# Gates of a gated recurrence in parts of 128, 128, 256 and 256 steps, spread over rounds 0 to 7

## The chip, the cores and the metric

The kernel runs on one core of a Trainium2 chip. The metric is the device time of one execution in microseconds.

## The reference

An mLSTM-like attention (batch 2, 8 heads, 768 steps, head size 40) feeds a soft mixture of experts and then a second, dense mixture:

```python
for t in range(S):                                 # attention: 16 (batch, head) pairs, S = 768
    m_new = np.maximum(f_gate[t] + m, i_gate[t])
    f_stab = np.exp(f_gate[t] + m - m_new); i_stab = np.exp(i_gate[t] - m_new); m = m_new
    C = f_stab * C + i_stab * outer(v[t], k[t]);   n = f_stab * n + i_stab * k[t]
    y[t] = sigmoid(o_gate[t]) * (C @ q[t]) / max(abs(n @ q[t]), 1)
x = y as 1536 rows of 320
logits = x @ phi                                   # 8 experts of 4 slots
slot_input = softmax(logits, 0).T @ x              # each expert: relu(s @ w1[e]) @ w2[e], F = 1024
x = softmax(logits, 1) @ slot_out
out = sum_e p[:, e] * (relu(x @ w1[e]) @ w2[e])    # second mixture, 4 experts over all 1536 rows
```

## The kernel before, in words

The attention is computed in six chunks of 128 steps (c), each in two rounds hf = 2c + b, one for each batch entry b: twelve rounds, 0 to 11. Inside a chunk the recurrence is a masked product of 128 by 128; between chunks a state is carried. All engines walk the same rounds, each through an order written out by hand, and meet at semaphores.

The **gates** come first. They are 16 rows (batch, head) of 768 steps. DVE makes the running maximum m by a scan (`maxima`, L682), the stabilised forget gates (`forget_gates`, L688), their sums within a chunk by a second scan (`gate_sums`, L696) and the key gates u (`key_gates`, L701). Before the change this is done in three parts: steps 0 to 127, 128 to 255, and 256 to 767 (`part`, L269). To go through TensorE at its fast type each gate is split into a high and a low piece: ScalarE writes the high ones (`gates_high`, L489), DVE the low ones (`gates_low`, L707, ends in `g_done`; `keys_low`, L712, ends in `gu_done`).

**GpSimd** turns the gates of a chunk into rows g_x, one for each head (`spread_rows`, L424, two buffers by hf % 2), masks the exponentials d_s (`affine_select`, L443) and makes the weighted keys kw_s (L455).

**TensorE** in round i: `exponents(i)` (L954, reads gu and g_x), `turn(i-3)` and `naturals(i-2)` (transposes of results), `spread(i)` (L967, decays for the state), `products(i-1)` (L989: probabilities by values, the state's update, the state by queries), `scores(i)` (L974), and in rounds 6 and 10 `logits` (L1043). `warm(n)` (L946) issues n matmuls whose result nobody reads. In rounds 0 and 1 four of them stand between exponents and products.

**ScalarE** in round hf: d_s from the exponents (`decays`, L522), e_t from the spread, x_t, th (from the chunk's nat_s), num_t. It also issues the loads of the chunks' queries and naturals (L559, L561).

**DVE** in round i: q_e (`query_decays`), `half_out(i-2)` (den, x_s), `new_state`, then `weights(i, 0)` and `(i, 1)` (pr_s, L787), `logits_out`. In round 0 the second part's low pieces and most of the third part's gates stand behind the weights (L810 to L815), in round 1 the third part's low pieces.

SP's queue loads the weights of the experts into a ring of five and two late buffers; the later ones wait for the attention's end (L381 to L396) and for experts that are done (L398 to L406).

## Time and profile before

| | us |
|---|---|
| median of 3 runs | 341.25 (340.77 to 341.33) |
| the profiled execution | 341.21 |
| its span | 339.5 |
| TensorE busy | 317.9 (94%) |
| DVE busy | 178.8 (53%) |
| ScalarE busy | 138.1 (41%) |
| GpSimd busy | 94.9 (28%) |

The page divides the span into 40 slices, names the chain of waits that ended last (71% of it on TensorE) and groups instructions by line. The attention lies in the first 93 us, the soft mixture up to about 131 us, the second mixture behind it. Round i begins where exponents(i) (L964) begins.

### The profile page before, as it was taken

What the parts mean: (1) busy time and instruction counts of PE and PEld (TensorE: products, weight loads), DVE (VectorE), ACT (ScalarE), POOL (GpSimd) and SP (SyncE); (2) the same over time, 40 slices, a digit from 0 to 9 for tenths busy, and PEclk for the clock granted to TensorE, in tenths of its full rate; (3) what the DMA queues carried; (4) which work ended last, traced back from release to release, by engine and by line L of the source; (5) the groups of instructions that cost most, each with busy time, mean ns of one, the idle gap of its engine ahead of it and who ended that gap; (6) DMA issues with size and microseconds to landing.
All of it is one profiled execution on the core that took longest, in us unless ns stands there. A gap on an engine that the chain in (4) does not pass through costs nothing.

```text
span 339.5 us, 6698 instructions
## 1 busy us (share of the span) xinstructions
PE 317.9 (94%) x2678; PEld 275.7 (81%) x2678; DVE 178.8 (53%) x346; ACT 138.1 (41%) x289; POOL 94.9 (28%) x108
## 2 busy tenths in 40 slices
PE   4649989998899999999999999999999999999995
PEld 4538867776764446999999999999999999999995
DVE  7996866766442216745353444354454454453533
ACT  5444464554221235444444354344344344322230
POOL 5375666451000005013424113324113334100000
PEclk9956999999999999999999999999999999999999
DMA  6999999998988999930000000000000000001102
GB/s 169 317 298 280 305 286 235 308 264 258 305 246 257 315 333 315 308 102 0 2 0 2 0 4 0 0 2 0 2 0 2 0 0 2 0 25 56 60 19 79
DMA packets 16791, 43.74 MB, mean 129 GB/s; under 512 B 1736, under 2 KB 7560, under 8 KB 16280
## 3 DMA queue, kind: packets, MB, share of 16 engines
q1 hardware_dynamic: 15784, 37.05, 37.0%
q10 hardware_dynamic: 976, 6.26, 6.3%
q8 instruction: 21, 0.34, 0.4%
q14 instruction: 10, 0.08, 0.1%
HBM read 41.34 MB, written 1.97 MB: 128 GB/s over the span
## 4 chain that ended last, share of the span: by engine, by line
PE 71%; DVE 3%; issue 1%; ACT 1%; DVEq 0%; ACTq 0%
PE psum L1211 17%; PE psum L1212 17%; PE psum L1213 16%; PE psum L1194 6%; PE psum L1123 3%; PE psum L1145 3%; PE psum L950 2%; PE psum L1178 1%; PE psum L1180 1%; PE psum L1137 1%; PE psum L1098 1%; DVE c_t L858 1%; PE psum L1183 0%; DVE acc L901 0%; PE psum L1001 0%
## 5 line engine op out<-in xcount | busy, mean ns | idle before, releaser
L1211 PE MATMUL psum<-w_hi,h_hi 128*128 128x320 f32 x384 | 119.9, 312 | 0.7 <-DVE h_lo L925 0.7
L925 DVE SCALAR_TENSOR_TENSOR h_lo<-psum,h_hi 128x512 fp32r<-128x512 f32 (+1 forms) x97 | 66.4, 685 | 102.2 <-ACT h_hi L643 102.2
L1212 PE MATMUL psum<-w_lo,h_hi 128*128 128x320 f32 x384 | 119.1, 310 | 0.0
L1213 PE MATMUL psum<-w_hi,h_lo 128*128 128x320 f32 x384 | 118.4, 308 | 0.0
L643 ACT ACTIVATE h_hi<-psum 128x512 fp32r<-128x512 f32 x96 | 57.3, 596 | 114.6 <-PE psum L1194 114.6
L1212 PEld LDWEIGHTS psum<-w_lo,h_hi 128*128 128x128 f32 x384 | 72.3, 188 | 3.7
L1211 PEld LDWEIGHTS psum<-w_hi,h_hi 128*128 128x128 f32 x384 | 72.2, 188 | 3.6 <-DVE h_lo L925 3.3
L1213 PEld LDWEIGHTS psum<-w_hi,h_lo 128*128 128x128 f32 x384 | 72.5, 189 | 0.0
L1194 PE MATMUL psum<-c_t,g_mix 128*128 128x512 f32 x96 | 37.9, 395 | 0.2 <-DVE g_mix L914 0.2
L471 POOL TENSOR_TENSOR w_lo<-ring,w_hi 128x320 fp32r<-128x320 f32 x24 | 21.1, 880 | 50.5 <-ACT w_hi L613 50.5
L465 POOL TENSOR_TENSOR w_lo<-ring,w_hi 128x512 fp32r<-128x512 f32 x12 | 15.3, 1298 | 62.2 <-ACT w_hi L590 62.2
L443 POOL TENSOR_SCALAR_AFFINE_SELECT d_s<-d_s 128x512 f32<-128x512 f32 x24 | 16.2, 695 | 20.7 <-ACT d_s L527 20.7
L950 PE MATMUL psum<-const_s 128*128 128x128 f32 x98 | 15.2, 304 | 4.2 <-DMA const_s<-in_const 4.2
L950 PEld LDWEIGHTS psum<-const_s 128*128 128x128 f32 x98 | 13.6, 213 | 6.0 <-DMA const_s<-in_const 4.2
L1194 PEld LDWEIGHTS psum<-c_t,g_mix 128*128 128x128 f32 x96 | 18.0, 188 | 0.5 <-DVE g_mix L914 0.4
L901 DVE SCALAR_TENSOR_TENSOR acc<-psum,p_n,acc 128x320 f32<-128x320 f32 x36 | 17.3, 544 | 0.9 <-PE psum L1213 0.9
L433 POOL TENSOR_TENSOR g_x<-g_r,const_s 48x512 fp32r<-48x512 f32 x12 | 15.9, 1329 | 5.6 <-DVE g_r L709 5.3
L527 ACT ACTIVATE d_s<-psum 128x512 f32<-128x512 f32 x24 | 13.9, 596 | 8.3 <-POOL kw_s L455 4.0
L1001 PE MATMUL psum<-pr_s,nat_s 128*41 128x128 f32 x192 | 13.8, 288 | 3.2 <-DVE pr_s L787 3.2
L795 DVE TENSOR_TENSOR q_e<-qk_s,e_t 104x512 f32<-104x512 f32 x10 | 8.7, 869 | 14.3 <-issue 11.2
L465 POOL TENSOR_TENSOR w1x_lo<-ring,w1x_hi 128x512 fp32r<-128x512 f32 x2 | 3.1, 1548 | 47.1 <-ACT w1x_hi L590 47.1
L787 DVE TENSOR_TENSOR pr_s<-psum,d_s 128x512 f32<-128x512 f32 x24 | 15.4, 685 | 1.4 <-PE psum L985 0.7
(153 smaller groups left out, 368.4 us busy)
## 6 DMA issues: line engine op xcount, KB each, us to landing
ring<-in_w2a SPq DMA_DIRECT2D x12, 640.0 KB, 22.4
ring<-in_w1a SPq DMA_DIRECT2D x6, 1024.0 KB, 22.2
ring<-in_w2b SPq DMA_DIRECT2D x8, 640.0 KB, 13.3
ring<-in_w1b SPq DMA_DIRECT2D x4, 1024.0 KB, 13.4
nat_s<-in_nat ACTq DMA_DIRECT2D x3, 968.0 KB, 11.3
qk_s<-in_qk_t ACTq DMA_DIRECT2D x8, 320.0 KB
late<-in_w2a SPq DMA_DIRECT2D x4, 640.0 KB, 15.3
late<-in_w1a SPq DMA_DIRECT2D x2, 1024.0 KB, 14.2
```

Of the source, the lines that this page charges most:

```text
L433: pool.tensor_tensor(g_x[0:48, hf % 2], g_r[0:48, P * c:P * c + P].unsqueeze(1).to_broadcast([48, 4, P]), own[0:48, 4 * b:4 * b + 4].unsqu ...
L443: pool.affine_select(out=d_s[:, a], in_=d_s[:, a], pattern=[[0, 4], [1, P]], compare_op=ALU.is_ge, fill=0.0, base=0, channel_multiplier=-1)\
L465: pool.tensor_tensor(low_part(hi, lo, k), w1_of(E1 + e)[0:kn, k, 512 * fb:512 * fb + 512], hi[0:kn, k, :], ALU.subtract).then_inc(done, 1)
L471: pool.tensor_tensor(w2_lo[:, f, :], w2_of(E1 + e)[:, f, :], w2_hi[:, f, :], ALU.subtract).then_inc(w2_lo_done, 1)
L643: act.activation(h_hi[:, i % HB], bank[i % 2][:], ACT.Relu).then_inc(hi_ready, 1)
L901: ins = dve.scalar_tensor_tensor(out=acc[:, t, :], in0=ps, scalar=p_n[:, t, e:e + 1], in1=acc[:, t, :], op0=ALU.mult, op1=ALU.add)
L925: dve.scalar_tensor_tensor(out=h_lo[:, i % HB, cols], in0=bank[i % 2][:, cols], scalar=0.0, in1=h_hi[:, i % HB, cols], op0=ALU.max, op1=AL ...
L950: pe.matmul(b[:, k], ident, const_s[:, k], start=True, stop=True)
L1194: pe.matmul(bank[i % 2][:], g_mix[:, e % 2, P * f:P * f + P], c_t[:, 512 * nb:512 * nb + 512], start=True, stop=True).then_inc(h_psum, 1)
L1211: pe.matmul(o, hi, w2_hi[:, f, :], start=(f == 0), stop=False)
L1212: pe.matmul(o, hi, w2_lo[:, f, :], start=False, stop=False)
L1213: ins = pe.matmul(o, lo, w2_hi[:, f, :], start=False, stop=(f == FT - 1))
```

## The change

The gates are cut into four parts, of 128, 128, 256 and 256 steps. Parts 0 and 1 are made ahead of round 0; `gates_low(1)` and `maxima(2)` follow the weights of round 0, `forget_gates(2)` those of round 1, `gate_sums(2)` those of round 2, `gates_low(2)` stands ahead of the weights of round 3; part 3 goes the same way over rounds 3, 4, 5 and 7. ScalarE's high pieces of parts 2 and 3 stand in rounds 3 and 6. The key gates are folded into `gate_sums`, the low pieces into one `gates_low` that writes the keys first. The sum scan restarts by being issued once for each 128 steps, in place of a mask row `cut`. The tiles are small and reused for each part; u_s and g_s lie in other tiles. Two memsets go from DVE to GpSimd, the constants' copy from DVE to ScalarE, and ScalarE fills the head rows of g_x, one half before and one after the first gates. GpSimd makes the g_x rows of both rounds of a chunk in the odd round ahead, behind the kw_s. Logits go ahead of the scores on TensorE and ahead of the weights on DVE. The warm matmuls of rounds 0 and 1 are 6 and 12 in place of 4 and 4.

```diff
-        part = [slice(0, P), slice(P, 2 * P), slice(2 * P, S)]
-        part_of = lambda c: min(c, 2)
+        part = [slice(0, P), slice(P, 2 * P), slice(2 * P, 4 * P), slice(4 * P, S)]
+        part_of = lambda c: (0, 1, 2, 2, 3, 3)[c]
+        wide = lambda p: part[p].stop - part[p].start
...
             for slot in range(2):
                 pool.memset(qk_s[slot][32:64, 0], 0.0).then_inc(pool_zero, 1)
+            pool.memset(u_s[64:96], 0.0).then_inc(u_zero, 1)
+            pool.memset(g_r[0:32].bitcast(F32), 0.0).then_inc(u_zero, 1)
             pool.wait_ge(pool_zero, 2)
-
+            pool.wait_ge(u_zero, 2)
             pool.wait_ge(const_two, 1)
-            pool.tensor_copy(g_x[64:P].rearrange("p b r t -> p (b r) t"),
-                             own[64:P].unsqueeze(2).to_broadcast([64, 8, P])).then_inc(heads_ready, 1)
-            pool.wait_ge(heads_ready, 2)
             def spread_rows(hf):
                 c, b = hf // 2, hf % 2
-                if b == 0 and c < 3:
-                    pool.wait_ge(g_done, c + 1)
+                if b == 0:
+                    pool.wait_ge(g_done, part_of(c) + 1)
+                pool.wait_ge(heads_ready, 2 * min(hf + 1, 2))
                 if hf >= 2:
                     pool.wait_ge(arg_ready, 2 * hf - 2)
...
                     pool.affine_select(out=d_s[:, a], in_=d_s[:, a], pattern=[[0, 4], [1, P]],
                                        compare_op=ALU.is_ge, fill=0.0, base=0, channel_multiplier=-1)\
                         .then_inc(masked, 1)
-                if hf + 2 < NHF:
-                    spread_rows(hf + 2)
                 if c < NC - 1:
                     if b == 0:
...
                         pool.tensor_tensor(kw_s[:, b, a], k_nat(c, b, a),
                                            d_s[:, a, :, P - 1:P].to_broadcast([P, 4, D]),
                                            ALU.mult).then_inc(kw_ready, 1)
+                if b == 1 and c < NC - 1:
+                    spread_rows(hf + 1)
+                    spread_rows(hf + 2)
             def w1_low(e, fb, done):
...
         @block.scalar
         def _(act):
             act.wait_ge(const_in, 16)
-            def parities(p):
-                n = part[p].stop - part[p].start
-                act.activation(gu[0:64, :, part[p]], mark[0:64].unsqueeze(2).to_broadcast([64, 2, n]),
+            act.activation(const_s[64:P, 2 * P:2 * P + 10], const_s[0:64, 2 * P:2 * P + 10], ACT.Copy)\
+                .then_inc(const_two, 1)
+
+            def parities(p0, p1):
+                n = P * (p1 - p0)
+                act.activation(gu[0:64, :, P * p0:P * p1], mark[0:64].unsqueeze(2).to_broadcast([64, 2, n]),
                                ACT.Copy).then_inc(gu_marks, 1)
+            def own_rows(b):
+                for rows in (slice(32, 64), slice(64, P)):
+                    act.activation(g_x[rows, b], own[rows, 4 * b:4 * b + 4].unsqueeze(2)
+                                   .to_broadcast([rows.stop - rows.start, 4, P]), ACT.Copy).then_inc(heads_ready, 1)
+
             def gates_high(p):
-                act.wait_ge(gcum_ready, p + 1)
-                act.activation(g_r[0:16, part[p]], g_cum[:, part[p]], ACT.Copy).then_inc(gr_hi, 1)
+                n = wide(p)
                 act.wait_ge(u_ready, p + 1)
                 for a in range(2):
-                    act.activation(gu[64:96, a, part[p]], u_s[64:96, part[p]], ACT.Copy,
+                    act.activation(gu[64:96, a, part[p]], u_s[64:96, 0:n], ACT.Copy,
                                    scale=mark[64:96, a:a + 1]).then_inc(gu_hi, 1)
-
-            parities(0)
-            act.activation(g_x[32:64].rearrange("p b r t -> p (b r) t"),
-                           own[32:64].unsqueeze(2).to_broadcast([32, 8, P]), ACT.Copy).then_inc(heads_ready, 1)
+                if p == 0:
+                    act.wait_ge(u_zero, 2)
+                act.wait_ge(gcum_ready, p + 1)
+                act.activation(g_r[0:16, part[p]], g_cum[:, 0:n], ACT.Copy).then_inc(gr_hi, 1)
+
+            parities(0, 1)
             act.wait_ge(const_two, 1)
+            own_rows(0)
             gates_high(0)
-            parities(1)
+            own_rows(1)
+            parities(1, 2)
             act.activation(marks[0:64], const_s[0:64, 2 * P + 10:CONST], ACT.Copy).then_inc(marks_ready, 1)
...
                     decays(hf, 1)
                     if hf == 0:
                         gates_high(1)
-                        parities(2)
-                    if hf == 1:
-                        gates_high(2)
+                        parities(2, NC)
                     if c >= 1:
-                        if hf == 2:
-                            act.wait_ge(gu_done, 6)
                         act.wait_ge(spread_ready, hf - 1)
                         if hf >= 3:
                             act.wait_ge(qe_ready, hf - 2)
                         act.activation(e_t[:], four(spread_b), ACT.Exp).then_inc(et_ready, 1)
                         act.activation(dec[:, c, 4 * b:4 * b + 4], four(spread_b)[:, :, P - 1], ACT.Exp)\
                             .then_inc(decay_done, 1)
+                if hf in (3, 6):
+                    gates_high(hf // 3 + 1)
                 if hf >= 3:
                     turned(hf - 3)
...
-            link(dve.memset(cut[:], 1.0))
-            link(dve.memset(cut[:, :, 0:1], 0.0))
-            dve.memset(u_s[64:96], 0.0)
-            dve.memset(g_r[0:32].bitcast(F32), 0.0)
-            link(dve.memset(g_s[:, 0:1], 0.0))
+            dve.memset(ones[:], 1.0)
+            link(dve.memset(m_s[:, 0:1], 0.0))
+            dve.memset(st_b[32:64, :], 0.0)
+            dve.memset(out_b[32:64, :], 0.0).then_inc(out_cleared, 1)
             dve.wait_ge(gates_in, 16)
...
             def gate_sums(p):
-                n = part[p].stop - part[p].start
-                dve.tensor_tensor_scan(g_cum[:, part[p]], cuts[:, 0:n], g_s[:, part[p]], 0.0,
-                                       ALU.mult, ALU.add).then_inc(gcum_ready, 1)
-
-            def key_gates(p):
+                n = wide(p)
+                for t in range(0, n, P):
+                    ins = dve.tensor_tensor_scan(g_cum[:, t:t + P], ones[:], g_s[:, t:t + P], 0.0,
+                                                 ALU.mult, ALU.add)
+                ins.then_inc(gcum_ready, 1)
                 dve.wait_ge(gcum_ready, p + 1)
                 dve.wait_ge(i_ready, p + 1)
-                dve.tensor_tensor(u_s[64:80, part[p]], i_s[:, part[p]], g_cum[:, part[p]], ALU.subtract)\
-                    .then_inc(u_ready, 1)
+                if p == 0:
+                    dve.wait_ge(u_zero, 2)
+                dve.tensor_tensor(u_s[64:80, 0:n], i_in[:, part[p]], g_cum[:, 0:n], ALU.subtract).then_inc(u_ready, 1)
             def gates_low(p):
-                dve.wait_ge(gr_hi, p + 1)
-                dve.tensor_tensor(g_r[32:48, part[p]], g_cum[:, part[p]], g_r[0:16, part[p]], ALU.subtract)\
-                    .then_inc(g_done, 1)
-
-            def keys_low(p):
+                n = wide(p)
                 for a in range(2):
                     dve.wait_ge(u_ready, p + 1)
                     dve.wait_ge(gu_hi, 2 * p + a + 1)
-                    dve.scalar_tensor_tensor(out=gu[96:P, a, part[p]], in0=u_s[64:96, part[p]],
+                    dve.scalar_tensor_tensor(out=gu[96:P, a, part[p]], in0=u_s[64:96, 0:n],
                                              scalar=mark[64:96, a:a + 1], in1=gu[64:96, a, part[p]],
                                              op0=ALU.mult, op1=ALU.subtract).then_inc(gu_done, 1)
+                dve.wait_ge(gr_hi, p + 1)
+                dve.tensor_tensor(g_r[32:48, part[p]], g_cum[:, 0:n], g_r[0:16, part[p]], ALU.subtract)\
+                    .then_inc(g_done, 1)
             maxima(0)
...
                     half_out(i - 2)
                 if i >= 2 and i % 2 == 0 and i // 2 < NC:
                     new_state(i // 2 - 1)
+                if i in (3, 7):
+                    gates_low((i + 5) // 4)
+                if i >= 6 and (i - 6) % 4 == 0 and i < NHF:
+                    logits_out((i - 6) // 4)
                 if i < NHF:
                     weights(i, 0)
                     weights(i, 1)
-                if i >= 6 and (i - 6) % 4 == 0:
-                    logits_out((i - 6) // 4)
                 if i == 0:
                     gates_low(1)
-                    keys_low(1)
-                    forget_gates(2)
-                    gate_sums(2)
-                    key_gates(2)
-                if i == 1:
-                    gates_low(2)
-                    keys_low(2)
+                if i in (0, 3):
+                    maxima(i // 3 + 2)
+                if i in (1, 4):
+                    forget_gates(i // 3 + 2)
+                if i in (2, 5):
+                    gate_sums(i // 3 + 2)
                 if i == 3:
                     shares()
...
                 if a == 0:
                     pe.wait_ge(gx_ready, hf + 1)
-                    if hf in (0, 2, 4):
-                        pe.wait_ge(heads_ready, 2)
-                        pe.wait_ge(gu_marks, hf // 2 + 1)
-                        pe.wait_ge(gu_done, hf + 2)
+                    if hf < 2:
+                        pe.wait_ge(heads_ready, 2 * hf + 2)
+                    if hf % 2 == 0:
+                        pe.wait_ge(gu_marks, min(c, 2) + 1)
+                        pe.wait_ge(gu_done, 2 * part_of(c) + 2)
                 if hf >= 1:
                     pe.wait_ge(d_ready, 2 * hf - 1 + a)
...
                 if 2 <= i < NHF:
                     spread(i)
                 if i < 2:
-                    warm(4)
+                    warm(6 + 6 * i)
                 if 1 <= i <= NHF:
                     products(i - 1)
+                if i >= 6 and i < NHF and (i - 6) % 4 == 0:
+                    logits((i - 6) // 4)
                 if i < NHF:
                     scores(i)
-                if i >= 6 and i < NHF and (i - 6) % 4 == 0:
-                    logits((i - 6) // 4)
                 if i >= NHF:
                     warm(4, arg_b[0])
             logits(NL - 1)
```

## Rows read from the trace of the kernel before

**Rows 1.** The page's 40 slices of 8.5 us: TensorE busy, granted TensorE clock, DMA, in tenths.

```profile
PE   4649989998899999999999999999999999999995
PEclk9956999999999999999999999999999999999999
DMA  6999999998988999930000000000000000001102
```

**Rows 2.** Windows: stretch, length, busy us (count) of PE, PEld, DVE, ACT, POOL, PEclk, DMA share, GB/s.

```profile
14.00:16.00 2.00, 0.32 (x6) 0.35 (x8) 1.90 (x5) 0.00 (x0) 0.07 (x1) 1.00 1.01 362
16.00:18.00 2.00, 0.75 (x14) 0.49 (x10) 1.97 (x3) 0.30 (x1) 2.00 (x3) 0.92 1.13 213
...
30.00:32.00 2.00, 2.00 (x17) 1.65 (x16) 1.46 (x4) 0.95 (x2) 0.00 (x0) 0.67 1.00 256
...
42.00:44.00 2.00, 1.15 (x5) 0.45 (x5) 1.93 (x5) 0.95 (x2) 0.88 (x2) 1.00 1.05 251
```

**Rows 3.** Timeline of TensorE: start, length (us), engine, line, operation, tiles, [idle before <-releaser].

```profile
8.40 0.71 PE L964 MATMUL psum<-g_x,gu 128*128 128x512 f32 x2 [0.62 <-DVE gu L716]
8.94 1.05 PE L950 MATMUL psum<-const_s 128*128 128x128 f32 x8
...
15.68 1.08 PE L1001 MATMUL psum<-pr_s,nat_s 128*41 128x128 f32 x16 [3.03 <-DVE pr_s L787]
...
26.99 1.94 PE L1001 MATMUL psum<-pr_s,nat_s 128*41 128x128 f32 x16
...
33.18 1.08 PE L1001 MATMUL psum<-pr_s,nat_s 128*41 128x128 f32 x16
```

**Rows 4.** The same timeline on DVE and GpSimd, 12 to 24 us.

```profile
12.94 1.27 DVE L684 TENSOR_TENSOR_SCAN m_s<-fi,m_s 16x512 f32<-16x512 f32 x1
...
17.08 1.36 POOL L455 TENSOR_TENSOR kw_s<-nat_s,d_s 128x160 f32<-128x160 f32 x2
...
21.64 1.35 DVE L704 TENSOR_TENSOR u_s<-i_s,g_cum 16x512 f32<-16x512 f32 x1
...
23.01 1.29 DVE L787 TENSOR_TENSOR pr_s<-psum,d_s 128x512 f32<-128x512 f32 x2
```

**Rows 5.** Groups by line, first 110 us: count, busy us, mean ns, idle before.

```profile
L787 DVE TENSOR_TENSOR pr_s<-psum,d_s 128x512 f32<-128x512 f32 x24 | 15.4, 685 | 1.4 <-PE psum L985 0.7 <-issue 0.5
...
L512 ACT ACTIVATE num_t<-psum 105x512 f32<-105x512 f32 x12 | 7.0, 579 | 2.3 <-PE psum L1019 2.3
```

**Rows 6.** Prices of gate work: groups by form, g_x rows (min/median/max ns), one timeline row.

```profile
L698 DVE TENSOR_TENSOR_SCAN g_cum<-cut,g_s 16x128 f32<-16x128 f32 x2 | 0.8, 411 | 0.1
...
L716 DVE SCALAR_TENSOR_TENSOR gu<-u_s,const_s,gu 32x512 fp32r<-32x512 f32 x2 | 1.4, 740 | 0.0
...
L709 DVE TENSOR_TENSOR g_r<-g_cum,g_r 16x512 fp32r<-16x512 f32 x1 | 0.7, 680 | 0.0
...
L433 POOL TENSOR_TENSOR g_x<-g_r,const_s x12: 1032/1340/1933, 7.0 to 69.5; 48x512 fp32r<-48x512 f32 x12
...
8.28 1.14 DVE L684 TENSOR_TENSOR_SCAN m_s<-fi,m_s 16x128 f32<-16x128 f32 x1
```

**Rows 7.** Timeline of TensorE: exponents(4) and exponents(8).

```profile
36.59 0.73 PE L964 MATMUL psum<-g_x,gu 128*128 128x512 f32 x2
...
60.68 0.73 PE L964 MATMUL psum<-g_x,gu 128*128 128x512 f32 x2
```

**Rows 8.** Timeline of DVE: the last x_s of half_out(1), then q_e(7) and that of half_out(5).

```profile
35.90 0.59 DVE L774 SCALAR_TENSOR_TENSOR x_s<-th,x_s 128x320 f32<-128x320 f32 x1
...
58.07 1.01 DVE L795 TENSOR_TENSOR q_e<-qk_s,e_t 104x512 f32<-104x512 f32 x1 [2.18 <-issue]
...
60.15 0.49 DVE L774 SCALAR_TENSOR_TENSOR x_s<-th,x_s 128x320 f32<-128x320 f32 x1
```

**Rows 9.** Waits, 0 to 110 us: who waited for whom, us in total, times, longest.

```profile
PE psum L1040 <- DVE l_q L780: 1.3, 2, 0.7
```

**Rows 10.** Timeline of ScalarE in round 4.

```profile
43.00 0.47 ACT L555 ACTIVATE th<-nat_s 128x320 f32<-128x320 f32 x1 [3.30 <-DMA nat_s<-in_nat]
```

More of the change, by code:

```diff
@@ L102, in mixture_kernel @@
         l_max = sb(att, "l_max", [P, NL])
+        with ExitStack() as gt:
+            kept_x = sb(gt, "kept_x", [P, 5, DM])
+            ones = sb(gt, "ones", [16, P])
+            m_s = sb(gt, "m_s", [16, 2 * P + 1])
+            g_cum = sb(gt, "g_cum", [16, 2 * P])
+            fi = sb(gt, "fi", [16, 2, S])
         x_s = sb(att, "x_s", [P, NT, DM])
@@ L136, in mixture_kernel @@
         u_ready = sem("u_ready")
+        u_zero = sem("u_zero")
         ident_in = sem("ident_in")
@@ L238, in mixture_kernel @@
         d_q = num_t[:, 0:3, :]
+        u_s = l_q[:, NL - 2:NL, :].rearrange("p q t -> p (q t)")
+        g_s = st_tmp[0:16].rearrange("p h d -> p (h d)")[:, 0:2 * P]
         token = lambda hf: (hf % 2) * NC + hf // 2
@@ L679, in _ @@
             f_in, i_in = fi[:, 0, :], fi[:, 1, :]
-            cuts = cut[:].rearrange("p c t -> p (c t)")
             def maxima(p):
-                first = GBIG if p == 0 else m_s[:, part[p].start - 1:part[p].start]
-                dve.tensor_tensor_scan(m_s[:, part[p]], f_in[:, part[p]], i_in[:, part[p]], first, ALU.add, ALU.max)\
-                    .then_inc(m_ready, 1)
-                dve.wait_ge(m_ready, p + 1)
-            def forget_gates(p):
-                now = slice(max(part[p].start, 1), part[p].stop)
-                last = slice(now.start - 1, now.stop - 1)
-                dve.tensor_tensor(i_s[:, part[p]], i_in[:, part[p]], m_s[:, part[p]], ALU.subtract)\
-                    .then_inc(i_ready, 1)
-                link(dve.tensor_tensor(g_s[:, now], f_in[:, now], m_s[:, last], ALU.add))
-                link(dve.tensor_tensor(g_s[:, now], g_s[:, now], m_s[:, now], ALU.subtract))
@@ L696, in gate_sums @@
-            def gate_sums(p):
-                n = part[p].stop - part[p].start
-                dve.tensor_tensor_scan(g_cum[:, part[p]], cuts[:, 0:n], g_s[:, part[p]], 0.0,
-                                       ALU.mult, ALU.add).then_inc(gcum_ready, 1)
-            def key_gates(p):
+                n = wide(p)
+                if p:
+                    link(dve.tensor_copy(m_s[:, 0:1], m_s[:, wide(p - 1):wide(p - 1) + 1]))
+                link(dve.tensor_tensor_scan(m_s[:, 1:n + 1], f_in[:, part[p]], i_in[:, part[p]],
+                                            m_s[:, 0:1] if p else GBIG, ALU.add, ALU.max))
@@ new lines, in maxima @@
+                dve.tensor_tensor(i_in[:, part[p]], i_in[:, part[p]], m_s[:, 1:n + 1], ALU.subtract)\
+                    .then_inc(i_ready, 1)
+            def forget_gates(p):
+                n = wide(p)
+                if p == 3:
+                    dve.wait_ge(state_ready, 2)
+                link(dve.tensor_tensor(g_s[:, 0:n], f_in[:, part[p]], m_s[:, 0:n], ALU.add))
+                link(dve.tensor_tensor(g_s[:, 0:n], g_s[:, 0:n], m_s[:, 1:n + 1], ALU.subtract))
+                if p == 0:
+                    link(dve.memset(g_s[:, 0:1], 0.0))
@@ L707, in gates_low @@
             def gates_low(p):
[L708 to L712 removed]
+                n = wide(p)
                 for a in range(2):
@@ L731, in _ @@
             gate_sums(1)
-            key_gates(1)
-            dve.memset(st_b[32:64, :], 0.0)
-            dve.memset(out_b[32:64, :], 0.0).then_inc(out_cleared, 1)
-            maxima(2)
             def shares():
```

14 lines of the change are left out of this document (2 added, 12 removed).

## The prediction

> **What bounds the kernel now.** Read in this order. First the page's slices: TensorE is busy nearly everywhere from the fifth slice on, and its granted clock is 1.0 except in slices three and four, the start of the attention, where it falls to half, that is from 2.4 to 1.2 GHz [rows 1]. Then the windows and TensorE's timeline of that stretch: TensorE works 0.32 us of the two from 14 to 16 us, and the mean clock of the windows (0.92 from 16 to 18, 0.67 from 30 to 32) puts the half clock from 17.8 to about 31.4 [rows 2]; products(0) waits 3.03 us for DVE and starts at 15.68, products(1) only at 26.99, products(2) at 33.18 [rows 3]. A round at full clock further on lasts 5.2 to 6.4 us, so the round between 15.68 and 26.99 has about 5 us too much. The other engines' timeline says why: DVE scans 512 columns of gates (12.94) before it weighs the first scores, and five 512-wide gate operations stand before the second weighting (23.01); GpSimd's kw_s starts at 17.08, behind the g_x row of round 2, which waits for the gates of chunk 1 [rows 4]. From round 3 on TensorE has the longest queue (exponents, turn, naturals, spread, products, scores, 5.2 us in a row). In the experts' part and the second mixture the chain of waits is TensorE throughout, and no weight's DMA is waited for. The DMA row is full to the eighteenth slice with one dent [rows 1], but what TensorE reads after the attention is released by TensorE's own progress and was never late; so an attention that ends X us earlier should end the kernel X us earlier, at least for X up to some 8 us.
>
> **The change, part by part.** I follow one time, the start of each round's products or exponents, against the old stamps. Unit prices: weighting one half 0.69, num_t 0.58 and e_t as much [rows 5], q_e with half_out 2.6, from 58.07 to 60.64 [rows 8], TensorE's matmuls by their timeline.
>
> *Up to the first exponents.* DVE drops two 0.7 us memsets (to GpSimd) and the copy of the constants (to ScalarE), GpSimd drops its cast of the head rows, ScalarE splits its own in two halves and takes the second after the gates. Old exponents(0) waited 0.62 us for the gu rows on DVE and began at 8.40 [rows 3]; now the keys are split before g_r, and the g_x row ends about 7.75. Gain 0.6; it would be none if ScalarE's longer list held d_s(0), and a loss of as much if each added half of the rows took a full 0.58.
>
> *Rounds 0 and 1.* The added warm matmuls cost time here: eight records (four matmuls) are 1.05 us [rows 3], so warm(6) is 1.6 and warm(12) 3.15. Scores(0) end at 11.0 as before, exponents(1) at 11.6, the filling at 14.75. Pr_s(0), no longer behind the 512-wide scan, is ready at 12.35: products(0) is bound by that filling, 14.75, 0.9 earlier than 15.68. After it 1.0 of products, 0.4 of update (kw_s(0) no longer queues behind a g_x row) and 1.1 of scores(1): 17.3, and pr_s(1) starts there instead of 23.01, since no gate work stands before it. GpSimd must do mask, kw and then two g_x rows in round 1 (rows of 1.03 to 1.93 [rows 6]); the first is ready at 17.0, just in time. Then exponents(2), naturals, spread (1.6): products(1) at 18.95 against 26.99, **8.0 earlier**.
>
> *Round 2.* Here DVE sets the pace: e_t(2) at 20.5 (ScalarE also issues two loads that wait for scores(1)), q_e and half_out 2.4 (beside less GpSimd work), th and num_t 1.0, naturals and spread 1.0, giving products(2) at 24.9 against 33.18, **8.3 earlier**. All of this assumes the full clock, as TensorE now has no idle stretch over 1 us before 28 us.
>
> *Wait in front of exponents(4).* The rows g_x of chunk 2 are made in round 3 and wait for g_done 3, which gates_low(2) gives only after half_out in round 3. In the old kernel these gates were long ready. There the last x_s of half_out ends at 36.49 and exponents(4) begins at 36.59; in round 7 it is 60.64 against 60.68 [rows 7, 8]. Now gates_low (two 32x256 and one 16x256) and a g_x row come in between. The 256-wide forms aren't in the trace: the bound above is 2.16 for three 512-wide ones (0.74, 0.74, 0.68 [rows 6]), the bound below 0.8, as if only the columns counted and the 512-wide rows stood beside GpSimd; I take 1.3, a little over half of the 512-wide, nearest to which the row of 0.68 stands. With 1.03 to 1.51 for the g_x row the wait is 1.9 to 3.7, taken 2.4, for TensorE has nothing to do: exponents stand first in its queue, and turn, naturals, products and scores of the round wait behind them. Exponents(4) at 30.7 against 36.59, **5.9 earlier**.
>
> *Rounds 4 to 6.* Gate work of maxima, forget_gates, gate_sums (an estimated 1.3, 0.9 and 1.3, half of the 512-wide rows with something for starting [rows 4]) stands at the end of DVE's rounds, where DVE then stood idle for 2.18 us in round 7 [rows 8]; cost nothing, or up to 1 us in a round whose gap is shorter. ScalarE's gates_high (1.3) in rounds 3 and 6 lies in its wait before th, 3.30 us in round 4 [rows 10]. The old round 5 lost time to the late DMA of nat_s: th waited until 43.00 [rows 10]. That load is issued in round 2 and moves with it, to about 36.0, 7.0 earlier; since the round was late by 2.4 anyway, little of that wait is left and 1 us is won back. Exponents(7): **6.9 earlier**.
>
> *Rounds 7 and 8.* Logits and logits_out ahead of scores and weights take away the 0.67 us that turn waited for l_q in round 7, and again in round 11 (1.3 in two waits [rows 9]); TensorE's sum stays. The weighting of that round starts 0.6 later, in time for its readers. But exponents(8) meets the second wait for gates_low(3) and the g_x row, 2.5 by the same rows. Exponents(8): **5.0 earlier**.
>
> *Rounds 8 to 12.* 0.67 once more, 0.4 since DVE's q_e and state no longer run beside a g_x row in even rounds, less 0.3 where in rounds 5 and 9 mask, kw and g_x row end at about the moment TensorE is free for the exponents. In sum **5.8 earlier** at the end of the attention, and as much at the end.
>
> The contention of DVE and GpSimd is plain in the rows: a 16x128 scan takes 0.41 alone and 1.14 beside GpSimd's g_x row [rows 6]. The Trainium skill, GPSIMD Engine Reference, section 8 (Key points), says that GpSimd shares its SBUF interfaces with VectorE and that instructions with two SBUF inputs contend; by that rule two g_x rows in one odd round hit DVE's gate pieces harder than one did, and the wait before exponents(8) would sit near its upper bound rather than at my value, 1 us more in the sum.
>
> **The sum.** The profiled execution took 341.21 us for a span of 339.5, and the median of the runs is 341.25, so they are the same. 341.2 - 8.3 + 2.4 - 1.0 + 2.5 - 0.67 - 0.67 - 0.4 + 0.3 = 335.4.
>
> **Rivals.** (1) *The two waits are hidden*: if DVE reaches gates_low before the masks and kw of GpSimd end, nothing stands before exponents(4) and (8). Then the nat_s landing (7.0 earlier) bounds the middle, 0.67, 0.67 and 0.1 follow: 332.8. For it: DVE's work before is faster without GpSimd beside it. Against: old half_out ended just at the exponents [rows 7, 8], so whatever follows it comes behind them. (2) *The clock still falls early*, so that the change doesn't do what it says: 13.6 us at half clock as before. TensorE has some 10 us of work at full clock in that stretch, of which 3.5 us of gaps absorb a part; about 4 more: 339.5. Against: TensorE is busy from 4 to 17 us now. (3) *The clock falls in a new wait*, which ends on the other side. The old fall came after 3.03 us without work, in a stretch in which TensorE worked 0.32 and then 0.75 of 2 us [rows 2, 3], while 0.85 us of idle from 42 to 44 left the clock at 1.0 [rows 2]; my waits of 2.4 and 2.5 lie between. If one of them brings a fall of the old length, TensorE, the bound of these rounds, loses up to half of 13.6, 6.8: 342.2. It decides from waits of about 3 us on. The Trainium skill, TensorE: Matmul & The Clock Gate, Part 1, speaks for this rival: it says the array's clock is halved when the engine has been idle and restored by activity.
>
> **How the numbers follow.** Forecast 0.57, with 334 to 337.5 as its own range (each wait 1.9 to 3.7, gate pieces hidden or 1 us). Rival 1 0.17, rival 2 0.12, rival 3 0.12; 0.02 for anything else. The range goes from 331.5 to 341.0: it takes in rival 1 and 2 and leaves out rival 3. A difference of 0.2% (0.7 us) is about what can be told from no change. Faster: forecast, rival 1 and most of rival 2, 0.82; same 0.06; slower 0.12.
>
> **What would show it.** Right: granted clock 1.0 from 16 to 32 us; products(1) near 19, products(2) near 25; exponents(4) and exponents(8) with 2 to 3 us of idle before them, released by GpSimd's g_x; no wait for l_q in rounds 7 and 11; everything after the attention shifted and unchanged. Wrong: a half clock anywhere after 8 us, exponents(4) with no wait, g_x in front of exponents in other rounds too (6, 10), or waits on DMA for nat_s or for weights that grow as the attention shrinks.

## The result and the profile after

| | before | after |
|---|---|---|
| median of 20 runs each, us | 341.29 | 339.22 |
| range of the runs, us | 340.53 to 344.53 | 338.16 to 340.96 |
| the profiled execution, us | 341.21 | 339.20 |
| its span, us | 339.5 | 337.4 |
| mean granted clock | 0.979 | 0.984 |

The ratio is 0.9919, 95% interval 0.9897 to 0.9942: 2.1 us faster where 5.8 were forecast. The runs after lie in two groups, nine at 338.2 to 338.8 with a mean clock of 0.988 to 0.990 and eleven at 339.2 to 341.0 with 0.982 to 0.985, so the granted clock is already a suspect. Medians below leave out an execution that is over 1.5% slower than the fastest of its kernel. First the page's slices after, TensorE, granted clock and DMA, as in [rows 1].

```profile
PE   4986997999999998999999999999999999999995
PEclk9997899799999999999999999999999999999999
DMA  6999999899989999980000000000000000001102
```

The half clock of slices three and four is gone; a shorter one has come in slices four and five, and another in the eighth. The windows of those stretches (columns as in [rows 2]) give lengths.

```profile
28.00:30.00 2.00, 0.30 (x6) 0.11 (x2) 1.87 (x6) 0.95 (x2) 0.00 (x0) 0.85 1.04 392
30.00:32.00 2.00, 0.89 (x2) 0.73 (x3) 1.96 (x4) 0.06 (x1) 1.98 (x2) 0.50 0.99 379
...
34.00:36.00 2.00, 2.00 (x17) 1.56 (x18) 1.25 (x5) 1.08 (x4) 0.93 (x3) 0.50 0.98 230
36.00:38.00 2.00, 2.00 (x44) 1.74 (x42) 1.61 (x5) 0.42 (x2) 0.00 (x0) 0.95 1.02 243
...
56.00:58.00 2.00, 0.51 (x10) 0.32 (x6) 1.91 (x5) 0.95 (x2) 0.33 (x1) 1.00 1.07 237
58.00:60.00 2.00, 1.24 (x9) 1.09 (x9) 0.91 (x2) 0.70 (x2) 1.73 (x3) 1.00 0.89 317
60.00:62.00 2.00, 2.00 (x16) 1.37 (x15) 0.37 (x1) 1.44 (x5) 2.00 (x4) 0.53 0.77 165
62.00:64.00 2.00, 2.00 (x36) 1.85 (x34) 1.86 (x6) 0.03 (x1) 0.04 (x1) 0.62 0.77 164
```

A mean of 0.85 over 2 us is 0.6 us at half clock. With that at each end, the first fall lasts from 29.4 to 36.2, some 6.8 us, and the second (1.9 and 1.5 us) from 60.1 to 63.5, some 3.4 us. TensorE's timeline shows what stands ahead of each (L972 is the exponents, L1009 the products, L1057 the logits).

```profile
14.97 1.08 PE L1009 MATMUL psum<-pr_s,nat_s 128*41 128x128 f32 x16
...
24.82 1.08 PE L1009 MATMUL psum<-pr_s,nat_s 128*41 128x128 f32 x16
...
31.11 1.22 PE L972 MATMUL psum<-g_x,gu 128*128 128x512 f32 x2 [2.81 <-POOL g_x L435]
...
34.33 1.93 PE L1009 MATMUL psum<-pr_s,nat_s 128*41 128x128 f32 x16
...
38.62 0.73 PE L972 MATMUL psum<-g_x,gu 128*128 128x512 f32 x2
...
48.98 1.26 PE L1057 MATMUL psum<-x_t,phi_s 128*32 128x128 f32 x24 [0.32 <-ACT x_t L534]
...
58.76 0.74 PE L972 MATMUL psum<-g_x,gu 128*128 128x512 f32 x2 [2.25 <-POOL g_x L435]
...
65.46 0.74 PE L972 MATMUL psum<-g_x,gu 128*128 128x512 f32 x2
```

Products(2) start at 24.82 against 33.18 [rows 3], 8.4 us earlier. Exponents(4) and (8) wait 2.81 and 2.25 us, and the first wait is itself the place where the clock falls; the second fall begins 1.4 us after its wait has ended. Products(3), in round 4, last 1.93 us in place of 1.08, as products(1) did in the old kernel [rows 3]. What TensorE waits for comes from the other engines.

```profile
28.63 0.87 DVE L727 SCALAR_TENSOR_TENSOR gu<-l_q,const_s,gu 32x256 fp32r<-32x256 f32 x2
...
29.53 0.41 DVE L731 TENSOR_TENSOR g_r<-g_cum,g_r 16x256 fp32r<-16x256 f32 x1
...
30.02 2.03 POOL L435 TENSOR_TENSOR g_x<-g_r,const_s 48x512 fp32r<-48x512 f32 x2 [2.67 <-DVE g_r L731]
```

The last x_s of half_out ends at 28.6, gates_low takes 1.3 us and one g_x row 1.02 (2.03 for two). Where the 8.4 us go is told by the starts of exponents(i) in both traces:

| round i | start before | start after | earlier | the round that follows lasts, before and after |
|---|---|---|---|---|
| 4 | 36.59 | 31.11 | 5.48 | 5.28, 7.51 |
| 5 | 41.87 | 38.62 | 3.25 | 6.49, 5.38 |
| 6 | 48.36 | 44.00 | 4.36 | 6.27, 7.26 |
| 7 | 54.63 | 51.26 | 3.37 | 6.05, 7.50 |
| 8 | 60.68 | 58.76 | 1.92 | 5.35, 6.70 |
| 9 | 66.03 | 65.46 | 0.57 | 5.70, 5.20 |
| last turn | 91.31 | 89.39 | 1.92 | |
| first of the second mixture | 133.77 | 131.86 | 1.91 | |

The two rounds at half clock, 4 and 8, lose 2.23 and 1.35 us; round 6 loses 0.99 at full clock. Of the 1.92 us left at the last turn only 0.57 stand in front of exponents(9); the other 1.35 are won behind it. Behind the attention nothing changes. A half clock after 8 us is what the prediction had named as a sign that it was wrong.

### The profile page after: what moved, and what is told of

It is laid out like the page before. It is cut to its first block, busy times and chain, and to the rows that moved or that the text cites. A ratio compares the mean times of both kernels' runs of the same rounds, so it can differ in the third digit from the quotient of the medians.

```text
span 337.4 us, 6766 instructions
## 1 busy us (share of the span) xinstructions
PE 319.5 (95%) x2698; PEld 278.4 (82%) x2698; DVE 178.6 (53%) x357; ACT 140.1 (42%) x296; POOL 92.1 (27%) x109
## 4 chain that ended last, share of the span: by engine, by line
PE 81%; DVE 6%; issue 4%; ACT 3%; POOL 1%; DMA 1%; ACTq 1%; SPq 0%; DVEq 0%; POOLq 0%
PE psum L1219 17%; PE psum L1220 17%; PE psum L1221 17%; PE psum L1202 6%; PE psum L957 4%; PE psum L1131 3%; PE psum L1153 3%; PE psum L1009 2%; ACT d_s L541 1%; PE psum L972 1%; PE psum L1027 1%; PE psum L993 1%; PE psum L1186 1%; DVE x_s L780 1%; PE psum L1188 1%
## 5 line engine op out<-in xcount | busy, mean ns | idle before, releaser
L932 DVE SCALAR_TENSOR_TENSOR h_lo<-psum,h_hi 128x512 fp32r<-128x512 f32 (+1 forms) x97 | 66.4, 685 | 102.3 <-ACT h_hi L655 102.2
L957 PE MATMUL psum<-const_s 128*128 128x128 f32 x118 | 17.6, 302 | 4.5 <-DMA const_s<-in_const 4.5
L957 PEld LDWEIGHTS psum<-const_s 128*128 128x128 f32 x118 | 16.0, 211 | 6.4 <-DMA const_s<-in_const 4.5
L435 POOL TENSOR_TENSOR g_x<-g_r,const_s 48x512 fp32r<-48x512 f32 x12 | 12.8, 1084 | 8.3 <-DVE g_r L731 4.9
L972 PE MATMUL psum<-g_x,gu 128*128 128x512 f32 x24 | 9.6, 484 | 5.6 <-POOL g_x L435 5.5
L625 ACT ACTIVATE w_hi<-ring 128x320 fp32r<-128x320 f32 x32 | 14.8, 463 | 0.0
```

The lines of the kernel that those rows point to most:

```text
L932: dve.scalar_tensor_tensor(out=h_lo[:, i % HB, cols], in0=bank[i % 2][:, cols], scalar=0.0, in1=h_hi[:, i % HB, cols], op0=ALU.max, op1=AL ...
L957: pe.matmul(b[:, k], ident, const_s[:, k], start=True, stop=True)
```

## The experiments

Theory: the two new waits bring a half clock that costs more than half of the missing time. Rivals: longer gate work or queues of the new order, transfers, or that the gain came from something other than the moved gates.

**fill_waits: the waits kept, TensorE kept busy in them.**

```diff
+                if i in (3, 7):
+                    pe.wait_ge(d_ready, 2 * i + 1)
+                    warm(9, arg_b[0])
                 if i >= NHF:
```

> The changed kernel with nine matmuls whose result nobody reads between scores(3) and exponents(4), and between scores(7) and exponents(8). Theory A (the two waits on g_x are real, and each also lets TensorE's clock fall; the falls cost 2.2 us in round 4 and 1.35 us in round 8): the waits stay (2.8 and 2.25 us, less what is filled), the granted clock stays at 1.0 behind them, rounds 4 and 8 last 5.3 us instead of 7.5 and 6.7, and the kernel takes about 335.7 us, 1% less than the changed one. Theory B (the clock's fall hides behind waits for DVE, ScalarE and the DMA of nat_s): rounds 4 and 8 stay within 0.5 us and the time stays near 339.

Measured: 336.98 us, ratio 0.9869 (0.9823 to 0.9915), where theory A had 335.7; the profiled execution took 336.8 for a span of 335.1. TensorE's timeline, and the windows of the first wait:

```profile
28.16 2.27 PE L957 MATMUL psum<-const_s 128*128 128x128 f32 x18
31.04 0.73 PE L972 MATMUL psum<-g_x,gu 128*128 128x512 f32 x2 [0.60 <-POOL g_x L435]
...
36.22 0.73 PE L972 MATMUL psum<-g_x,gu 128*128 128x512 f32 x2
...
42.78 0.73 PE L972 MATMUL psum<-g_x,gu 128*128 128x512 f32 x2 [0.29 <-POOL g_x L435]
...
49.77 0.73 PE L972 MATMUL psum<-g_x,gu 128*128 128x512 f32 x2
```
```profile
28.00:30.00 2.00, 2.00 (x22) 1.88 (x19) 1.88 (x5) 0.95 (x2) 0.05 (x1) 1.00 1.05 405
30.00:32.00 2.00, 1.40 (x10) 1.07 (x10) 1.96 (x4) 0.43 (x1) 1.98 (x2) 1.00 0.99 380
```

Exponents(4) start where they did (31.04 for 31.11), with the clock at 1.0 throughout; round 4 lasts 5.18 us and round 8 5.17. So the fall is made by TensorE's idleness in the wait. The gross cost of both falls is 3.9 us (7.51 - 5.18 and 6.70 - 5.17), but the last turn comes only 2.34 earlier: rounds 5 to 7, 20.14 us after, last 21.27 here. Round 5 alone takes 6.56 in place of 5.38, its end bound by DVE and by the pair of g_x rows (0.29 in front of exponents(6)). The intervals of this kernel and of the change overlap a little; the trace tells them apart, the times alone would not. Nor did the filling keep the clock up in every execution: three of six had a mean clock of 1.0 (336.6 to 337.0 us), the others 0.990 to 0.995.

**gates_earlier: the waits shortened.** forget, gate_sums and gates_high of parts 2 and 3 one round earlier where needed, and gates_low at the end of rounds 2 and 6.

```diff
-                if i in (3, 7):
-                    gates_low((i + 5) // 4)
...
+                if i in (2, 6):
+                    gates_low(i // 4 + 2)
```

> The changed kernel with the gates of part 2 one round earlier (forget_gates in round 0, gate_sums in 1, gates_high in 2, gates_low behind the weights of round 2) and gates_low(3) behind the weights of round 6. Theory A: no wait stands in front of exponents(4) and exponents(8), the clock stays at 1.0, and the time is that of rival 1 of the prediction, about 332.8 us. Theory B (the waits only stand in for another limit, the landing of nat_s or DVE's rounds): exponents(4) and (8) come no more than 1 us earlier than in the changed kernel and the time stays above 337.

Measured: 335.45 us, ratio 0.9811 (0.9769 to 0.9853), the lowest median of this study, but 2.6 us above theory A's 332.8. TensorE's timeline:

```profile
29.06 0.73 PE L972 MATMUL psum<-g_x,gu 128*128 128x512 f32 x2 [0.37 <-POOL g_x L435]
...
54.31 0.73 PE L972 MATMUL psum<-g_x,gu 128*128 128x512 f32 x2 [0.48 <-POOL g_x L435]
...
84.51 0.55 PE L1048 MATMUL psum<-const_s,x_s 128*128 128x128 f32 x3 [0.84 <-DVE x_s L780]
...
122.76 1.28 PE L1153 MATMUL psum<-ring,x_s 128*32 128x320 f32 x16 [1.36 <-DMA ring<-in_w2a]
...
128.76 0.50 PE L1202 MATMUL psum<-c_t,g_mix 128*128 128x512 f32 x1 [0.49 <-DVE g_mix L921]
```

The clock is 1.0 up to the end of the work. Waits of 0.4 to 0.5 us for a g_x row are left. The last turn comes 6.80 us earlier than in the kernel before, but the second mixture starts 5.01 earlier. The missing 1.8 us stand in the chain: experts' matmuls wait for a weight, for the first time, and so does ScalarE in the waits of 90 to 140 us:

```profile
ACT w_hi L625 <- DMA ring<-in_w2b: 1.7, 1, 1.7
```

**second_wait_gone: only gates_low(3) earlier,** at the end of round 6; gates_low(2) stays in round 3.

> The changed kernel with gates_low(3) behind the weights of round 6 in place of round 7, so that only the wait in front of exponents(8) goes. Theory A (waits and clock falls add up): the 2.25 us wait goes, the fall in round 8 with it (1.35 us), the first wait and its fall stay; some of it shows up as rounds that are bound by DVE or by the g_x rows, so 2.5 to 3.6 us less than the changed kernel, 335.6 to 336.7 us at the same state of the clock. Theory B (the end of the attention is bound elsewhere): under 1 us.

Measured: 338.11 us, ratio 0.9894 (0.986 to 0.9928); profiled 340.44. TensorE's timeline and the waits for DMA:

```profile
31.62 1.22 PE L974 MATMUL psum<-g_x,gu 128*128 128x512 f32 x2 [2.82 <-POOL g_x L435]
...
57.39 0.73 PE L974 MATMUL psum<-g_x,gu 128*128 128x512 f32 x2 [0.48 <-POOL g_x L435]
...
132.29 0.55 PE L1204 MATMUL psum<-c_t,g_mix 128*128 128x512 f32 x1 [1.83 <-DVE g_mix L923]
```
```profile
ACT w_hi L625 <- DMA ring<-in_w2b: 3.0, 1, 3.0
PE psum L1155 <- DMA ring<-in_w2a: 0.5, 1, 0.5
```

The wait of 2.82 brings its half clock (rounds 4 and 8 last 7.65 and 5.68 us), the wait of 0.48 none. Exponents(9) come 2.4 us earlier than in the changed kernel, the last turn 1.80 earlier (87.59), but the first matmul of the second mixture not at all (132.29), and the time is 1.1 us less where 2.5 to 3.6 were forecast. The weights were late here after an attention only 3.7 us shorter than before, and the wait of 1.83 us that this gave TensorE brought a half clock too, from about 132.6. The length of the attention alone doesn't set this: in fill_waits it was 4.3 us shorter and all of it arrived. What made the weights later in this execution is not shown.

**gates_later: the waits made longer.** gates_low(2) and (3) moved behind the weighting of rounds 3 and 7.

> The changed kernel with gates_low(2) and gates_low(3) behind the weights of rounds 3 and 7 in place of ahead of them: each wait in front of exponents(4) and (8) grows by the 1.29 us of the weights, to 4.1 and 3.5 us, and is long enough for longer falls of the clock. Theory A: 2.6 us for the waits and up to 3.4 us more of half clock, half of it lost, so 342 to 344 us, slower than the kernel before. Theory B (waits hidden behind the landing of nat_s and other limits): 339 to 340 us.

Measured: 343.11 us, ratio 1.0043 (1.0003 to 1.0083). TensorE's timeline, and the windows of the first fall:

```profile
32.18 1.13 PE L972 MATMUL psum<-g_x,gu 128*128 128x512 f32 x2 [4.00 <-POOL g_x L435]
...
60.95 1.22 PE L972 MATMUL psum<-g_x,gu 128*128 128x512 f32 x2 [3.91 <-POOL g_x L435]
...
68.63 0.73 PE L972 MATMUL psum<-g_x,gu 128*128 128x512 f32 x2
```
```profile
32.00:34.00 2.00, 1.82 (x7) 1.49 (x8) 1.93 (x4) 1.09 (x2) 1.92 (x3) 0.58 1.13 317
34.00:36.00 2.00, 2.00 (x15) 1.28 (x15) 0.86 (x3) 0.60 (x3) 1.38 (x4) 0.57 0.97 231
```

Each wait grows by 1.2 to 1.7 us and the time goes up by 3.9, as theory A said, but not by longer falls: the first lasts 3.4 us (32.3 to 35.7) behind the longer wait, where it was 6.8, and round 4 6.70 us for 7.51; the second lasts some 6.8 us (59.6 to 66.4), where it was 3.4, and round 8 7.68 for 6.70. In sum the half clock is as long as in the changed kernel, and the last turn comes 3.2 us later, of which the waits are 2.9. The same change, with its gates one step later, is slower than the kernel before, by 0.4% and barely beyond its interval: the rival on the other side lay that near.

**filling_of_four and filling_alone: is it the longer filling?** The first has warm(4) in the changed kernel, the second adds the longer filling to the kernel before.

```diff
-                    warm(6 + 6 * i)
+                    warm(4)
```
```diff
-                    warm(4)
+                    warm(6 + 6 * i)
```

> The changed kernel with four filling matmuls in rounds 0 and 1 as before, in place of six and twelve. If the added filling keeps the clock up: with less of it TensorE is idle for about 2 us around 13 to 15 us, the clock falls there as in the kernel before, and the time goes up by 2 to 4 us to about 342. If it does not matter: products(0) starts up to 1.5 us earlier, near 13.5, the clock stays and the time is 338 to 339.

> The kernel before with six and twelve filling matmuls in rounds 0 and 1 in place of four and four, and nothing else. If the filling by itself keeps the clock up, the stretch from 17.8 to 31.4 us at half clock goes and rounds 1 and 2 shorten by about 4 us: 337 us. If the early gain of the change was the order of DVE's and GpSimd's work, the clock still falls or its fall hides behind the gate work that DVE does until 23 us: within 1 us of 341.3.

Measured: 339.04 us (ratio 0.9927, 0.9892 to 0.9962) and 341.63 us (0.999, 0.9958 to 1.0022). Windows of the first, and under them of the second:

```profile
16.00:18.00 2.00, 0.34 (x1) 0.35 (x2) 1.97 (x4) 0.00 (x0) 2.00 (x4) 0.88 1.07 270
18.00:20.00 2.00, 2.00 (x7) 1.24 (x6) 1.06 (x1) 1.09 (x2) 1.62 (x3) 0.50 1.06 279
```
```profile
16.00:18.00 2.00, 0.66 (x13) 0.40 (x8) 1.97 (x4) 0.40 (x1) 2.00 (x3) 1.00 1.03 202
...
20.00:22.00 2.00, 1.15 (x3) 0.44 (x2) 1.97 (x2) 0.46 (x1) 2.00 (x2) 0.50 1.04 279
```

With four matmuls the profiled execution stood 2.38 us in front of exponents(2), and the clock fell there; four of its ten runs had a mean clock of 0.995 and took 338.4 to 338.7, so it doesn't always fall. In the median the filling changes nothing. Alone it only puts the old fall off from 17.8 to 20 us and makes it shorter; TensorE still waits for GpSimd's kw_s, and then for ScalarE's num_t, which stands behind gates_high and so behind DVE's 512-wide gates:

```profile
18.41 0.51 PE L1011 MATMUL psum<-nat_s,kw_s 128*40 128x41 f32 x16 [1.75 <-POOL kw_s L455]
...
25.28 0.96 PE L1030 MATMUL psum<-const_s,num_t 105*128 105x105 f32 x4 [4.13 <-ACT num_t L512]
```

So the gain up to products(2) is not that of the filling. It is that of the moved gates with the other moves made beside them (memsets, copies, the order on GpSimd), which no run takes apart.

**logits_first_alone: the order of logits in the kernel before.**

```diff
+                if i >= 6 and i < NHF and (i - 6) % 4 == 0:
+                    logits((i - 6) // 4)
                 if i < NHF:
                     scores(i)
-                if i >= 6 and i < NHF and (i - 6) % 4 == 0:
-                    logits((i - 6) // 4)
```

> The kernel before with the logits ahead of the scores and of the weights, and nothing else. By the prediction the two waits of 0.67 us for l_q go and nothing takes their place: 1.3 us less than before, about 339.9 us. Rival: scores, and with them the weighting of rounds 6 and 10, come 1 us later, and the exponentials of the next round wait for it: no change, 341.2.

Measured: 341.02 us, ratio 0.9964 (0.9924 to 1.0003): not told from no change by the times. In its trace both waits for l_q are gone, and rounds 7 and 11 last 5.18 and 6.38 us for 6.05 and 7.10, 0.87 and 0.72 less, where 0.67 each was forecast (round 11 up to the naturals of round 12). TensorE's last turn in this trace:

```profile
89.37 0.55 PE L1040 MATMUL psum<-const_s,x_s 128*128 128x128 f32 x3 [0.84 <-DVE x_s L774]
```

That is where it stands in the changed kernel (89.39), and this execution took 339.06 us. It had won 0.5 us up to exponents(7), by a half clock of some 10 us in place of 13.6, and 1.45 behind them. In these two traces, then, the order of logits alone wins as much at the last turn as the whole change, and of the 8.4 us of the early rounds nothing was left. The medians (341.02 and 339.22, with intervals that overlap) leave room for a small rest.

**earlier_rows_first and earlier_rows_first_only: the last of the wait.** In gates_earlier the exponents still wait 0.4 us for a g_x row. Both kernels make the first row of the odd round ahead of kw_s; the first also has ScalarE's gates_high behind x_t.

```diff
+                if b == 1 and c < NC - 1:
+                    spread_rows(hf + 1)
...
                 if b == 1 and c < NC - 1:
-                    spread_rows(hf + 1)
                     spread_rows(hf + 2)
```

> gates_earlier with GpSimd making the first g_x row of an odd round ahead of the kw_s (the second stays behind them), and with ScalarE's gates_high behind x_t. In gates_earlier exponents 4, 6 and 8 still waited 0.37, 0.29 and 0.48 us for g_x and the logits of round 6 waited 0.32 us for x_t. These four waits go, so the attention ends 1.0 to 1.5 us earlier. If the kernel's end is then bound by the landing of the last weights, as the wait of 1.36 us for w2a of expert 7 in gates_earlier says, the whole takes the same 335.4 us and that wait grows to about 2.5 us; if it isn't, 334.2 us.

> gates_earlier with the first g_x row of each odd round ahead of the kw_s, and ScalarE's gates_high where gates_earlier has it. Theory A (the g_x rows behind the kw_s are what exponents 4, 6 and 8 wait for, 1.1 us in sum): these waits go, exponents(9) comes 1 us earlier, the whole 0 to 1 us earlier since the weights' landing bounds it. Theory B (the order on GpSimd only shifts the wait to the kw_s and to d_s): exponents(9) within 0.3 us.

Measured: 336.4 us (0.9825, 0.9775 to 0.9875) and 336.64 us (0.9832, 0.9762 to 0.9902), neither told from gates_earlier. The wait for g_x at exponents(4) and (8) is gone, but the turn of round 3 waits instead; TensorE's timeline of earlier_rows_first:

```profile
23.42 0.55 PE L1049 MATMUL psum<-const_s,x_s 128*128 128x128 f32 x3 [0.97 <-DVE x_s L781]
```

Two falls of some 3.4 us follow in this execution, from 25.5 and from 39.1, and its last turn comes at 86.86, 2.4 us later than in gates_earlier, where 1.0 to 1.5 earlier was forecast; all the 4.5 us by which it is ahead of the kernel before arrive at the second mixture. In the other kernel that wait was 2.55 us at 24.53, and its profiled clock fell for 13.7 us (338.1 us); the run of the same kernel with the clock at 1.0 took 334.0.

**earlier_loads_swapped and earlier_one_load_less: the late weights.** The first issues w1 and w2 of expert 7 ahead of those of expert 8 (the first of the second mixture). The second leaves out the load of w2 of expert 7, so that its output differs.

```diff
-            for n in range(LATE + 2, E1 + 1):
-                sp.wait_ge(l1_psum, before(n) + 1)
-                load_w1(n)
             for n in range(LATE + 2, NW):
-                if n > E1:
-                    sp.wait_ge(l1_psum, before(n) + 1)
-                    load_w1(n)
+                sp.wait_ge(l1_psum, before(n) + 1)
+                load_w1(n)
                 sp.wait_ge(l2_done, before(n) + 1)
```

> gates_earlier with the loads after the attention in the order w1 and w2 of expert 7, then w1 and w2 of the first expert of the second mixture (before: w1, w1, w2, w2). The wait of 1.36 us for w2a of expert 7 goes, since 1.25 MB less lie ahead of it. If all that counts is the sum of bytes that must land before the second mixture, the wait comes back at w1b or w2b (1.7 us at w2b in gates_earlier) and the time stays within 0.5 us of 335.4; if only the order counted, 1.4 us less, 334.0 us.

> gates_earlier without the load of w2 of expert 7 (1.25 MB); expert 7 reads the w2 of expert 0 that still lies in that ring slot, so its output is another. Theory A (in gates_earlier the landing of the last weights bounds the end of the soft mixture: the attention ended 4.9 us earlier than in the changed kernel and the kernel only 3.1): the waits for w2a (1.36) and w2b go and the second mixture starts 42.5 us after the last turn as in the other kernels, 1.8 us earlier: about 333.6 us by the median, 334.3 for a run like the profiled one. Theory B (something else took the 1.8 us): no change, 335.4.

Measured: 337.58 us (0.9868, 0.9808 to 0.9928) and 336.98 us (0.9821, 0.9756 to 0.9886). The profiled execution of the first had the shortest span of all that were profiled, 332.7 us: last turn at 84.19, second mixture at 127.19, so 6.6 of the 7.1 us won in the attention arrived, and the chain no longer waits for w2a. What is left among the waits of 90 to 140 us is one:

```profile
ACT w_hi L598 <- DMA ring<-in_w1b: 1.4, 1, 1.4
```

So in that execution the order counted, and not only the sum of bytes. But its other runs took 335.6 to 339.3 us with mean clocks down to 0.989, and the intervals of this kernel and of gates_earlier overlap: the times don't tell which is better. The second can't decide: its profiled execution had a half clock in the attention, which ended only 2.8 us earlier than before (last turn at 88.48), and no weight was waited for. Whether removing a load would bring back the 1.8 us remains open.

**high_behind_turn: round 6.** fill_waits, with ScalarE's gates_high behind x_t.

```diff
-                if hf in (3, 6):
-                    gates_high(hf // 3 + 1)
                 if hf >= 3:
                     turned(hf - 3)
+                if hf in (3, 6):
+                    gates_high(hf // 3 + 1)
```

> The kernel with filling in its two waits (fill_waits), and besides ScalarE's gates_high behind x_t in rounds 3 and 6 instead of ahead of it. In fill_waits round 6 lasted 6.99 us against 6.27 in the kernel before, and TensorE's logits matmuls there began at 47.75, behind x_t (47.10, 0.36 and 0.25 us long), which came behind gates_high (0.90 and 0.41 us). Theory A: gates_high on ScalarE ahead of x_t is what makes round 6 longer; then x_t is ready about 1.3 us sooner, the logits begin as soon as the update of the state is through, and round 6 lasts 6.3 to 6.7; the end comes 0.3 to 0.7 us sooner than 337.8, about 337.3. Rival B: the excess comes from the start of the round, where the pair of g_x rows on GpSimd slows DVE's last x_s (1.01 instead of 0.49 us) and so th, num_t and the naturals; then round 6 stays at 6.8 to 7.1 us, the time at 337.8, and gates that come 0.5 us later might make the wait in front of exponents(8) longer by nothing, as gates_low still has DVE's half_out ahead of it.

Measured: 337.14 us, ratio 0.9856 (0.9783 to 0.993). ScalarE and TensorE in round 6:

```profile
46.61 0.39 ACT L533 ACTIVATE x_t<-psum 128x256 f32<-128x256 f32 x1
...
47.17 0.90 ACT L504 ACTIVATE gu<-l_q,const_s 32x256 fp32r<-32x256 f32 x2
...
48.27 1.00 PE L1057 MATMUL psum<-x_t,phi_s 128*32 128x128 f32 x24
```

Round 6 (43.69 to 50.29) lasts 6.60 us in place of 6.99, and the logits no longer wait. So 0.4 of the 0.7 us excess over the old 6.27 was gates_high ahead of x_t; the other 0.3 stands at the round's start, naturals waiting 0.28 for num_t behind an x_s slowed by the g_x pair. Theory A holds for the larger part, rival B for the rest; the time alone tells nothing (337.14 for 336.98 in fill_waits; the 337.8 of the expectation is the median of all its six executions).

## Why the prediction was right and where it failed

The range (331.5 to 341.0) held the time and the sign was right; the forecast, 5.8 us faster, was almost three times too much. That the range held the time was partly luck: its upper end was there for rival 2, whose early fall did not come, and it left out rival 3, whose mechanism came at a smaller size.

*Up to products(2): right.* Forecast 14.75, 18.95 and 24.9 for products(0), (1) and (2), measured 14.97, 19.34 and 24.82, at full clock. Exponents(0) came at 8.24 instead of 7.75, which cost nothing later.

*The two waits: right in place, cause and size.* Forecast 2.4 and 2.5 us, measured 2.81 and 2.25, released by GpSimd's g_x behind DVE's gates_low, whose three instructions took 1.28 (0.87 + 0.41) for 1.3. By the rule on shared interfaces (the Trainium skill, GPSIMD Engine Reference, section 8, Key points) I had put the wait before exponents(8) up to 1 us higher; it was at the lower value. The contention itself is there, elsewhere: beside the pair of g_x rows DVE's x_s took 1.00 us (at 43.29) for 0.49 [rows 8].

*The clock: the step that failed.* The forecast let TensorE idle 2.4 and 2.5 us at no cost beyond the wait, and gave a fall in a new wait a chance of 0.12 and a threshold of about 3 us. Both waits were under 3 us, and a half clock came with each. The rival had the mechanism, but not the size: the falls lasted 6.8 and 3.4 us, not 13.6, and cost 3.6 us in rounds 4 and 8 by the table, 2.3 net by fill_waits, where 6.8 was its price. The Trainium skill, TensorE: Matmul & The Clock Gate, Part 1, says that idleness halves the clock and activity brings it back. The trace agrees (0.50 from 30 to 32 us, in and behind a wait of 2.81), and fill_waits shows it for this kernel. A longer wait did not mean a longer fall: in gates_later a wait of 4.00 us brought 3.4 us of half clock.

*Rounds 4 to 6: failed.* I let them win back 1.0 us, since the load of nat_s moves with its round. In fill_waits, at full clock, they last 5.18, 6.56 and 6.99 us against 5.28, 6.49 and 6.27: 0.7 lost, nothing won. TensorE's wait for num_t in round 5 did shrink, from 0.84 to 0.50 us, but two g_x rows now end late in that round. And gates_high, costed at nothing under "its wait before th", lay in round 6 ahead of x_t, for which TensorE's logits wait: my cover was in the wrong place, as the logits had been moved forward too. high_behind_turn prices that at 0.4.

*Logits: right*, a little better than forecast (0.87 and 0.72 for 0.67 each). From exponents(9) to the last turn 1.35 us are won, where the terms of rounds 8 to 12 came to 0.8.

*"X us earlier ends X us earlier, up to some 8": failed, though it cost nothing here.* After the change X is 1.9 and all of it arrives; fill_waits' 4.3 arrive too. But 6.8 became 5.0 in gates_earlier, and 3.7 became 1.5 in second_wait_gone, where weights were waited for. The full DMA row [rows 1] was a warning; that no weight had been late before was no evidence for a shorter attention. But the loss doesn't follow the gain: 4.5 us in earlier_rows_first arrived in full, and 7.1 in earlier_loads_swapped but for 0.5.

The account of the forecast's 5.8 against fill_waits' 4.3 at the last turn, and the 1.9 of the change, is then: 1.7 for rounds 4 to 6 (1.0 hoped for and 0.7 lost), some tenths the other way, and 2.3 net for the clock.

## What to carry to other kernels

Each wait of a microsecond or more that a new order puts in front of TensorE should be priced twice, once as the wait and once as a half clock in it or behind it, which may come or not. Filling the two waits here with matmuls whose result nobody reads delayed nothing (exponents(4) at 31.04 for 31.11) and won back 2.3 us at the last turn, and moving the producer a round earlier won more (335.45 against 339.22). When a step is moved forward on one engine, look at which instruction its new neighbours on the other engines now delay. And before a stage is shortened by more than a microsecond or two, look at the full DMA row under it.

## What the runs showed that I had not expected

- Waits of 2.25 to 2.82 us were enough for a half clock here, waits of 0.3 to 0.6 were not; in between both happened: falls came after 0.97 us (earlier_rows_first) and 1.83 us (second_wait_gone), none after 0.84 and 1.36 us (gates_earlier, at 84.51 and 122.76). It isn't a fixed toll: filling_of_four ran with a mean clock from 0.973 to 0.995 in ten executions of one program.
- The length of a fall varies: 13.6 us before, 10 in filling_alone (20 to about 30), 6.8 and 3.4 after, 3.4 and 6.8 in gates_later. The second fall after the change began 1.4 us after TensorE had work again, so that it hit a full round.
- The time goes largely, but not only, with the mean clock: earlier_rows_first_only took 334.0 us at 1.0 and 338.1 and 338.5 at 0.978 and 0.989, but gates_earlier took 334.3 in one execution at 1.0 and 337.3 in another, and no trace here shows why. A comparison of two versions needs several runs even where most differ little.
